# Two-head attention in nine full tiles instead of ten, with values and transposes put further behind the scores

## The diff under test

The two 64-row tails of a pair become one 128-row tile, so a pair has nine tiles; k columns of head 1 meet the tail's zero-padded queries so that both heads land in their own rows. The probabilities of a tile are transposed in 11 groups (nine of four blocks, one of four and one of one for the tail) into a buffer that holds a whole pair. The values of both heads go to the two halves of the partitions side by side, so that one copy takes the output out. Transposes and values of earlier pairs are put in a new fixed order between the scores, up to two pairs behind; all 16 pairs are written out instead of looped. The addition of 1e-9 and the fill factor move from VectorE to GpSimd, q's scaling to ScalarE's copy (GpSimd scales only the half that it subtracts). The weights that VectorE splits before GpSimd takes over go from nine to five, and two steps of the first chunk are placed among the last transposes.

```diff
-TILES = 2 * len(QB)
+TILES = 9
+GROUPS = 11
+PIECES = 5
...
+            pT = [sb1(f"pT{i}", [P, KB, SEQ]) for i in range(2)]
...
-        AHEAD1, AHEAD2 = 9, 12
+        AHEAD1, AHEAD2 = 5, 12
...
+        # TensorE: score, inside
+                if n > 1:
+                    pe.wait_ge(s_mask, n - 1)
+                q, khi, klo = q_t[p % 2], k_hi[p % 2], k_lo[p % 2]
+                if t == 4:
+                    for half in range(2):
+                        o = S[n % 2][:, half, :]
+                        for h in range(2):
+                            z = q[:, 4 * P:5 * P] if h == 0 else q[:, 5 * P:6 * P]
+                            for a, b, k0 in tail_of(h, half):
+                                pe.matmul(o[:, a:b], z, khi[:, h, k0:k0 + b - a], start=h == 0, stop=False)
+                                last = pe.matmul(o[:, a:b], z, klo[:, h, k0:k0 + b - a], start=False, stop=h == 1 and b == HALF)
...
+            def transpose(p, i):
...
+                if i == 0:
+                    pe.wait_ge(s_norm, TILES * p + 4)
+                elif i == 4:
+                    pe.wait_ge(s_norm, TILES * p + TILES)
+                if u > 1:
+                    pe.wait_ge(s_ev, u - 1)
...
+                    kb = i if i < 4 else i - 2
+                    for b in range(4):
+                        last = pe.transpose(o[:, b * P:(b + 1) * P], prob[p % 2][:, b, kb * P:(kb + 1) * P], ident[:])
...
+            def values(p, j):
...
                 for half in range(2):
+                    cols = slice(half * HALF, (half + 1) * HALF)
+                    for h in range(2):
+                        kb = 4 if j == 4 else j + 5 * h
+                        last = pe.matmul(XO[h * HD:(h + 1) * HD, half, 0:HALF], v_sb[p % 2][:, kb + (h if j == 4 or h == 0 else 1), :],
+                                         pT[p % 2][:, kb, cols], start=j == 0, stop=j == 4)
...
+            def two_pairs(m):
+
+                score(m, 0)
+                transpose(m - 2, 9)
+                score(m, 1)
+                values(m - 2, 0)
+                transpose(m - 2, 10)
+                score(m, 2)
+                transpose(m - 1, 0)
+                score(m, 3)
+                values(m - 2, 1)
...
+            for m in range(0, PAIRS, 2):
+                two_pairs(m)
...
+            # TensorE, after the last pair
+            transpose(p - 1, 9)
+            transpose(p - 1, 10)
+            for j in range(PIECES):
+                values(p - 1, j)
+            for i in range(4):
+                transpose(p, i)
             h_step(0, 0, True)
-            ff1_chunk(0, True, False)
+            h_step(0, 1, True)
+            for i in range(4, GROUPS):
+                transpose(p, i)
+            h_step(0, 2, True)
+            for j in range(PIECES):
+                values(p, j)
+            ff1_chunk(0, True, False, 3)
...
-            def factors(p, par, h):
-                dve.wait_ge(s_mask, TILES * p + len(QB) * (h + 1))
-                dve.tensor_scalar(ssum1[:, par, h, :], ssum[:, par, h, :], 1e-9, None, ALU.add).then_inc(s_sum1, 1)
-                dve.tensor_scalar(fill[:, par, h, :], ssum[:, par, h, :], 0.0, 1.0 / SEQ,
-                                  ALU.is_equal, ALU.mult).then_inc(s_rinv, 1)
-                dve.wait_ge(s_sum1, 2 * p + h + 1)
-                dve.reciprocal(rinv[:, par, h, :], ssum1[:, par, h, :]).then_inc(s_rinv, 1)
...
+            # VectorE
+            def two_tiles(p, t, of=None, late=0):
+                a, b = (p, t), (p, t + 1) if t + 1 < TILES else (p + 1, 0)
+                row_max(*a)
+                threshold(*a)
+                if of is not None and late:
+                    inverse(of, late)
+                row_max(*b)
+                threshold(*b)
+                if of is not None and not late:
+                    inverse(of, late)
+                mask(*a)
+                mask(*b)
...
+            # GpSimd
+            for m in range(PAIRS):
+                normalise(m - 1, 1)
+                split_q(m + 1)
+                normalise(m, 0)
+                split_k(m + 1)
+            normalise(PAIRS - 1, 1)
```

More of the change, by code:

```diff
@@ L23 @@
 TT = CH // P
+PTW = 5 * P
+QW = 2 * SEQ + P
 def build(nc, qkT, v10, tau, w1, w2, out):
@@ L120, in build, with tail_of, tile_out @@
             sem(n) for n in ("s_ab", "s_b", "s_c", "s_ch", "s_cl2", "s_o", "s_oev", "s_out"))
[L123 to L133, removed]
+        LEFT = SEQ % P
+        ZERO_A = 4 * P + LEFT
+        BQ = ZERO_A + P
+        def tail_of(h, half):
+            if h == 0:
+                return [(0, HALF, half * HALF)]
+            if half == 0:
+                return [(0, HALF, LEFT)]
+            return [(0, HALF - LEFT, LEFT + HALF), (HALF - LEFT, HALF, 0)]
+        def tile_out(p, t):
+            if t == 4:
+                return ptail[p % 2][:, 0:SEQ]
+            h, b = t // 5, t - 5 * (t // 5)
+            return prob[p % 2][:, b, h * SEQ:(h + 1) * SEQ]
         NW1, NW2 = 2 * NF1, 3 * NF2
@@ L167, in _ @@
[L167 to L186, removed]
@@ L187, in _ @@
-            sp.wait_ge(s_lo, 2 * (PAIRS - 2))
-            load_qk(PAIRS - 1, 1)
+                    rows = slice(half * HD, (half + 1) * HD)
+                    raw = qk_raw[p % 2]
+                    sp.dma_start(raw[rows, 0, :, :], qkT[p, :, 0, :, :]).then_inc(s_qk[p % 2], 16)
+                    sp.dma_start(raw[rows, 1, 0, LEFT:], qkT[p, :, 1, 0, 0:SEQ - LEFT]).then_inc(s_qk[p % 2], 16)
+                    sp.dma_start(raw[rows, 1, 0, 0:LEFT], qkT[p, :, 1, 0, SEQ - LEFT:]).then_inc(s_qk[p % 2], 16)
@@ new lines, in load_qk, with load_v @@
+                    sp.dma_start(raw[rows, 1, 1, :], qkT[p, :, 1, 1, :]).then_inc(s_qk[p % 2], 16)
+            def load_v(p):
+                sp.dma_start(v_sb[p % 2][:], v10[p, :, :].rearrange("p (k d) -> p k d", k=KB + 1)).then_inc(s_v[p % 2], 16)
+            for half in range(2):
+                sp.dma_start(qk_raw[0][half * HD:(half + 1) * HD, 0, :, :], qkT[0, :, 0, :, :]).then_inc(s_qk0[0], 16)
+            sp.dma_start(tau_sb[:], tau).then_inc(s_tau, 16)
+            for half in range(2):
+                rows = slice(half * HD, (half + 1) * HD)
+                sp.dma_start(qk_raw[0][rows, 1, 0, LEFT:], qkT[0, :, 1, 0, 0:SEQ - LEFT]).then_inc(s_qk0[1], 16)
+                sp.dma_start(qk_raw[0][rows, 1, 0, 0:LEFT], qkT[0, :, 1, 0, SEQ - LEFT:]).then_inc(s_qk0[1], 16)
+                sp.dma_start(qk_raw[0][rows, 1, 1, :], qkT[0, :, 1, 1, :]).then_inc(s_qk0[1], 16)
@@ L189, in _ @@
+            load_qk(1)
+            load_v(0)
+            load_v(1)
+            for p in range(2, PAIRS):
+                if p == 2:
+                    sp.wait_ge(s_loA, 2)
+                sp.wait_ge(s_lo, 2 * (p - 1))
+                load_qk(p)
+                if p > 3:
+                    sp.wait_ge(s_V, PIECES * (p - 3))
+                    load_v(p - 2)
             for p in (PAIRS - 2, PAIRS - 1):
-                sp.wait_ge(s_pv, KB * (p - 1) + 1)
-                load_v(p, p % 2)
+                sp.wait_ge(s_V, PIECES * (p - 1))
+                load_v(p)
@@ L192, in _ @@
+            sp.wait_ge(s_lo, 2 * PAIRS)
             for q in range(NW1 + NW2):
@@ L230, in transposes @@
[L230 to L291, removed]
-                transposes(p, par, 7, 0)
-                score_next(8)
-                values(p, par, 4)
-                transposes(p, par, 7, 1)
-                values(p, par, 5)
-                score_next(9)
-                transposes(p, par, 8, 0)
-                score_next(10)
-                values(p, par, 6)
-                transposes(p, par, 8, 1)
-                values(p, par, 7)
-                values(p, par, 8)
@@ L305, in _ @@
-            pe.sem_inc(s_T, 1)
-            pe.sem_inc(s_pv, 1)
-            pe.wait_ge(s_id, 2)
-            pe.wait_ge(s_loA, 2)
-            for t in range(TILES):
-                if t == len(QB):
-                    pe.wait_ge(s_lo, 2)
-                score(0, 0, t, True)
-            score(1, 1, 0, True)
-            with pe.Fori(0, PAIRS // 2 - 1) as i:
-                pair(2 * i, 0, i, TILES)
-                pair(2 * i + 1, 1, i, TILES)
-            pair(PAIRS - 2, 0, PAIRS // 2 - 1, TILES - 1)
@@ L318, in _, with score @@
-            pair(PAIRS - 1, 1, PAIRS // 2 - 1, 0)
+            def score(p, t):
+                if p >= PAIRS:
+                    return
+                n = TILES * p + t
+                if n == 0:
+                    pe.wait_ge(s_zero, 4)
+                    pe.wait_ge(s_loA, 2)
+                elif n == 4:
+                    pe.wait_ge(s_lo, 2)
+                elif t == 0:
+                    pe.wait_ge(s_lo, 2 * p + 2)
+                if n > 1:
+                    pe.wait_ge(s_mask, n - 1)
+                q, khi, klo = q_t[p % 2], k_hi[p % 2], k_lo[p % 2]
+                if t == 4:
+                    for half in range(2):
+                        o = S[n % 2][:, half, :]
```

(304 more changed lines are left out.)

319 lines of the change are left out of this document (75 added, 244 removed).

## What the kernel has to compute

```python
# attention: batch 4, 8 heads, seq 576, head_dim 64
scores = (1 / np.sqrt(64)) * np.matmul(q, k.transpose(0, 1, 3, 2))
thresh = np.max(scores, axis=-1, keepdims=True) - tau
scores = np.where(scores >= thresh, scores, -1e9)
attn = np.exp(scores - np.max(scores, axis=-1, keepdims=True))
attn = attn / (np.sum(attn, axis=-1, keepdims=True) + 1e-09)
x = np.matmul(attn, v)            # -> x: 2304 tokens x 512
# first feed-forward, d_ff 2048
h = x @ w_in
x = (h * np.tanh(log1p(exp(h)))) @ w_out     # softplus is h itself above 20
# second feed-forward, d_ff 1536
out = ((x @ w_a) * (x @ w_b)) @ w_out2
```

## The kernel as it stood

| | before |
|---|---|
| median of 3 runs | 1264.41 us (1261.25 to 1265.44) |
| profiled execution: its own time / span | 1263.25 us / 1261.4 us |
| PE, DVE, ACT, POOL busy over the span | 95%, 61%, 47%, 25% |
| attention, 20 to 383 us: PE, DVE, ACT, POOL busy | 328.17, 303.61, 263.61, 226.55 us |
| first feed-forward chunks, 383 to 452 us: PE, DVE, POOL busy | 56.12, 64.02, 35.87 us of 69 |
| 452 to 700 us: PE, DVE busy | 246.88, 205.55 us of 248 |

### Its profile

How to read it: one execution, slowest core, us unless ns; L and a number is a source line. 1 busy time by engine, 2 the same in 40 slices (tenths; PEclk the granted TensorE clock), 3 DMA queues, 4 the chain that set the end, 5 groups by cost and what they waited for, 6 DMA issues and landing times.

```text
span 1261.4 us, 20445 instructions
## 1 busy us (share of the span) xinstructions
PE 1193.5 (95%) x6680; PEld 1037.1 (82%) x6680; DVE 773.0 (61%) x1576; ACT 588.1 (47%) x1197; POOL 320.6 (25%) x273
## 2 busy tenths in 40 slices
PE   5989899898988889999999999999999999999998
PEld 3656556555557789999999999899999999999997
DVE  7888988888867989788878889622212121121211
ACT  4767777686775554454544455532212121121211
POOL 5576665756643510000000003461000000000000
PEclk9999999999999999999999999999999999999999
DMA  7223223232122310000000001230000000000000
GB/s 171 49 48 76 68 54 90 48 95 48 32 90 68 93 42 1 1 0 0 0 0 0 0 9 60 76 110 16 25 1 25 0 24 1 0 25 0 25 1 26
DMA packets 24503, 47.18 MB, mean 37 GB/s; under 512 B 2320, under 2 KB 11536, under 8 KB 22544
## 3 DMA queue, kind: packets, MB, share of 16 engines
q1 hardware_dynamic: 24464, 46.67, 14.0%
HBM read 41.94 MB, written 4.72 MB: 37 GB/s over the span
## 4 chain that ended last, share of the span: by engine, by line
PE 61%; DVE 9%; issue 2%; POOL 1%; ACT 0%; DMA 0%; DVEq 0%; SPq 0%; ACTq 0%
PE AB L322 4%; PE OB L390 4%; PE BB L324 4%; PE OB L389 4%; PE AB L323 4%; PE AB L324 4%; PE BB L323 4%; PE BB L322 4%; PE OB L388 4%; PE YB L322 4%; PE YB L324 4%; PE YB L323 4%; PE HB L324 4%; PE HB L322 4%; PE HB L323 4%
## 5 line engine op out<-in xcount | busy, mean ns | idle before, releaser
L850 DVE TENSOR_TENSOR bc<-AB,bc 128x384 f32<-128x384 f32 x72 | 40.1, 557 | 263.0 <-ACT bc L624 263.0
L920 POOL TENSOR_TENSOR W<-stage,W 128x512 fp32r<-128x512 f32 x59 | 86.7, 1487 | 399.2 <-ACT W L443 399.2
L624 ACT ACTIVATE bc<-BB 128x384 f32<-128x384 f32 x72 | 35.3, 490 | 261.0 <-PE BB L324 258.0
L454 ACT ACTIVATE e_sb<-S,nmax 128x576 f32<-128x576 f32 (+1 forms) x157 | 116.4, 741 | 68.1 <-DVE nmax L659 67.2
L893 POOL TENSOR_SCALAR prob<-prob,rinv,fill 128x576 f32<-128x576 f32 (+1 forms) x160 | 133.6, 854 | 52.6 <-DVE rinv L689 46.2
L322 PE MATMUL YB<-g_hi,W 128*128 128x384 f32 x384 | 130.5, 340 | 17.1 <-DVE g_lo L770 16.9
L226 PE MATMUL S<-qk_hi 128*128 128x288 f32 x314 | 108.7, 360 | 39.9 <-DVE prob L675 31.8
L238 PEld LDWEIGHTS PT<-ident,prob 128*128 128x128 f32 (+1 forms) x720 | 91.5, 142 | 62.2 <-issue 32.4
L659 DVE TENSOR_REDUCE nmax<-S 128x1 f32<-128x576 f32 (+1 forms) x157 | 118.4, 754 | 38.9 <-PE S L227 38.9
L238 PE MATMUL PT<-ident,prob 128*128 128x128 f32 (+1 forms) x720 | 133.6, 286 | 3.6 <-POOL prob L893 2.1
L675 DVE SCALAR_TENSOR_TENSOR prob<-S,thr,e_sb 128x576 f32<-128x576 f32 (+1 forms) x157 | 127.3, 811 | 8.8 <-ACT e_sb L454 1.4
(11 more groups left out here) (77 smaller groups left out, 2665.8 us busy)
## 6 DMA issues: line engine op xcount, KB each, us to landing
stage<-w SPq DMA_DIRECT2D x68, 256.0 KB, 2.6
qk_raw<-qkT SPq DMA_DIRECT2D x30, 576.0 KB, 7.2
v_sb<-v SPq DMA_DIRECT2D x16, 320.0 KB, 2.9
out<-xT SPq DMA_DIRECT2D x18, 256.0 KB, 2.6
qk_raw<-qkT SPq DMA_DIRECT2D x4, 288.0 KB, 4.3
tau_sb<-tau SPq DMA_DIRECT2D x1, 0.5 KB, 3.9
```

Source lines behind the costliest of these rows:

```text
L454: act.activation(e_sb[t % 2][0:qn, :].rearrange("p (a s) -> p a s", a=2), scores_in(first, t)[0:qn, :, 0:HALF], ACT.Exp, bias=nmax[0:qn, t ...
L920: pool.tensor_tensor(w_slot(q, 1), stage[stage_of[q]][:], w_slot(q, 0).bitcast(f32), ALU.subtract).then_inc(s_wlo, 1)
```

## Expected

The prediction took VectorE's cycle in the attention as the limit, with TensorE close behind. From 1264 us it took off 51 for the attention and added 4 for the feed-forward weights: 1217 us, range 1196 to 1240.

## On the chip

The edit cost 0.58% of the run time.

The changed kernel takes 1271.21 us (median of 6 runs, 1269.84 to 1272.32) against 1264.65 us before (6 runs): a ratio of 1.0058, 95% interval 1.0042 to 1.0074, about 6.6 us slower. The forecast was 1217 us.

What follows compares the result with a forecast made beforehand.

Steps and rivals of the forecast that it cites:

- GpSimd, which has room: 77.75 of 120 us: Attention: GpSimd's idle time can take the 1e-9 additions from VectorE, 2.16 us of the 3.9 us a pair.
- the moved additions: Attention: the 1e-9 additions, 1.08 us each and two a pair, leave VectorE for GpSimd.
- I count 3.2 us a pair.: Attention: saving left of 3.9 us a pair because the other engines won't quite follow VectorE; 51 us in all.
- The drain counted as even: End of attention: a shorter wait on GpSimd's last normalising (8.31 us before) offsets one more pair's values left over.
- The four weights, 4 us: First feed-forward chunk: four more weights while GpSimd's subtractions stretch VectorE operations from 0.55 to 1.65 us; about 4 us lost.
- The way to the other side: Attention: fixed-order waits drop TensorE's granted clock below 0.96, 3 us more a pair, 1312 us; chance of slower 0.05.

## Afterwards

### Why the prediction was wrong

**The main cause.** The change was forecast to save 51 us in the attention, because VectorE has one tile and two additions less per pair of heads. VectorE did get that, nearly: its busy time in 120 us of the attention fell from 103.59 to 84.91 us, about 3.4 us a pair where 3.9 was forecast. But the steady pair took 22.2 us before and after, because the change closed a circle of waits through GpSimd, VectorE and TensorE. Moving the addition and the fill factor to GpSimd makes VectorE's reciprocal wait for them, in the middle of the tiles, and on GpSimd they stand behind the late normalising, the scaling and the splitting of q. The reciprocal waited 27.0 us for the fill factor over the attention, and the masks, the scores and the next normalising wait behind it in turn. What made the circle as long as the old pair is one instruction: GpSimd's scaling of q in the one-operation form took 3.155 us a pair on 64 rows, where the two-operation form took 1.151 us on 128 rows before. With that form alone put back the kernel took 1233.5 us, 37.7 us less than the changed one and 2.3% less than the kernel before. The pair fell by 3.0 us for the 2.0 us cut, and TensorE's granted clock came back from 0.93 to 1.00 with it. With the slow scaling left in and only the small operations taken back to VectorE, so that it waits for GpSimd no more, it took 1249.6 us. With both it took 1234.5 us.

**The step that failed.** "GpSimd, which has room: 77.75 of 120 us". The room was there, and GpSimd was still only 89.70 of 120 us busy afterwards. But a share of busy time says how much work fits, not when an answer comes. The prediction costed the moved operations at VectorE's saving and not at the position that they get on GpSimd, in front of a VectorE that now waits for them. And it gave the scaling of q no term, though the change cuts its form from two operations to one: that is the term worth 37.7 us.

**What the moved additions were.** The prediction priced an addition of 1e-9 on VectorE at 1.08 us. That is the mean of two kinds. In the kernel before:

```profile
142.28 0.15 DVE L685 TENSOR_SCALAR ssum<-ssum 128x5 f32<-128x5 f32 x1
...
151.65 2.65 POOL L874 TENSOR_TENSOR k_lo<-qk_raw,qk_hi 128x1152 fp32r<-128x1152 f32 x1 [4.74 <-ACT qk_hi L465]
...
152.13 2.19 DVE L685 TENSOR_SCALAR ssum<-ssum 128x5 f32<-128x5 f32 x1
```

One addition of a pair took 0.15 us, the other 2.19 us, and the long one ended with GpSimd's subtraction of k (154.32 and 154.30 us). Read so, about 2.0 of the 2.16 us a pair was already time in which VectorE waited for GpSimd, inside an instruction and without a semaphore. The change took this one away and put a semaphore's wait in its place.

**"I count 3.2 us a pair."** The size was close for the kernel without the long wait: with the scaling put back the pair took 19.2 us, 3.0 less than the 22.2 of before. (The prediction's 22.4 us comes from a count of masks, of which the trace holds 157 of 160.) That is in part luck: the sum takes VectorE's work for the limit, but with the small operations put back on VectorE as well the pair stayed at 19.2 us. Even then the kernel gained 29.7 us on the kernel before and not 47: the last mask came 40.2 us earlier (321.63 against 361.79 us) and not 51, and behind it the drain cost 5.3 us more (33.0 against 27.7 us) and the four weights 4 to 5.

**The drain counted as even.** It was not. The last mask starts 4.2 us earlier than before (357.56 against 361.79 us), but the slow stretch of the first feed-forward begins 1.2 us later (390.68 against 389.52), so the drain costs about 5.4 us more. The values of pair 15 still run in one block at the end, and ScalarE's next step for the feed-forward stands behind the copy that waits for it:

```profile
382.70 5.07 PE L273 MATMUL XO<-pT,v_sb 128*64 128x288 f32 x40
...
387.82 0.65 ACT L522 ACTIVATE xT<-XO 128x576 f32<-128x576 f32 x1 [6.50 <-PE XO L273]
...
389.46 0.56 DVE L806 SCALAR_TENSOR_TENSOR m_e<-m_n,m_r 128x384 f32<-128x384 f32 x1 [13.31 <-ACT m_r L626]
```

This is read from the traces; no run tried it alone.

**The four weights, 4 us.** Right in size. With nine weights on VectorE again the kernel took 1265.98 us, 5.2 us less. In the stretch in which GpSimd splits weights, a VectorE operation takes 1.65 us instead of 0.55, and a block of two weights 5.46 us instead of 3.29. The Trainium skill, "SBUF — State Buffer", Who interferes with whom, says that a VectorE instruction with two SBUF inputs contends with a GpSimd instruction that reads SBUF. The trace agrees: the operations stretched from 0.55 to 1.65 us read both inputs from SBUF while GpSimd subtracts there.

**The loss, added up from the traces.** The scores end 4.2 us earlier (outside the ten steady pairs, which took as long as before), the drain costs 5.4 us more and the weights 4.0 to 5.2 us: 5.2 to 6.4 us later in all, against 6.6 us between the medians.

**The way to the other side** in the prediction had the sign and a part of the cause: it put the blame on TensorE's waits and a granted clock below 0.96, at 3 us more a pair. The clock did fall, to 0.93 from 140 to 260 us, and TensorE's work at the lower level lies on the chain. But it came back to 1.00 when one GpSimd instruction was shortened, so it followed the waiting, and the pair got no longer.

### What to carry to other kernels

Before an operation is moved to an engine with idle time, write down what stands before it there and who waits for its result: here three engines of fixed order that waited for one another took 21.4 us a pair, 10.9 and 8.2 and 2.1 us one after the other, though none of them was full. When all engines lose busy time and the kernel gets no faster, follow the chain once round for a single period; the longest instruction in it that nobody meant to change is the first to try. And a weight moved out of a slow stretch saves only the difference between the slow and the fast rate, since its block of work is still to be done.

### What the runs showed of the hardware

A one-operation multiply on GpSimd (64 x 1152, float32, in place) took 3.155 us; the same rows with a second multiply by 1.0 took 1.154 us, and 128 rows in that form 1.151 us. Nothing else was edited between the first two. All 15 one-operation multiplies of this shape took 3.13 to 3.16 us, so it was not a neighbour that slowed some of them; why the form is slow stays open. GpSimd's two-input subtraction of 1152 elements took 2.634 us, so the one-operation multiply with a single input was slower than an operation with two.

An addition on VectorE (128 x 5, one operation) took 0.15 us, and 2.19 us when it started inside GpSimd's subtraction of k, with whose end it ended.

The Trainium skill, "GPSIMD Engine Reference", 2.1 Instruction dispatch, gives about 2.5 cycles per element as the floor of two-input work; with the page's clock of 1.2 GHz that is an estimate of 2.4 us for 1152 elements. The two-input subtraction is near it with 2.634 us.
